# One block of engine programs for three stages, with semaphores at their borders

## The chip, the cores and the metric

The kernel runs on one core of a Trainium2 chip. A core has five engines with an instruction stream each: TensorE (PE, matmuls and weight loads), VectorE (DVE), ScalarE (ACT), GpSimd (POOL) and SyncE (SP, which here issues every DMA). They run side by side and meet only at semaphores. The metric is the device time of one execution in microseconds, lower is better, as the median of several runs.

## What is computed

Three layers in a row, on 4 batches of 768 tokens with 384 features:

```python
# 1: gated linear recurrence over time, 8 heads of 48
cur = u * kt (outer) vt
y[t] = rt @ (state + cur);  state = wt * state + kt (outer) vt
# 2: hidden layer with a convolution of three taps over time
h = relu(x @ w_in);  out = (h * sigmoid(conv3(h))) @ w_out
# 3: four attention experts with causal softmax, each token weighs the top two
ye = softmax(scale * q @ k.T) @ v @ wo[e];  out += weight[e] * ye
```

Each layer reads the whole output of the one before: the middle one as `x_dram`, the last as `z_dram`, both in device memory with features as rows.

## The kernel before, in words

Three functions, called in order, are the three stages.

- `recurrence` (L255) takes the time axis in N = 24 chunks of 128 tokens (6 in each batch). PE forms the scores, the state and the outputs of a chunk; DVE scales and masks; ACT builds diagonals and copies the outputs out of PSUM (`take_y`, L494); POOL forms products; SP loads and stores. In its last chunks it already prepares the middle stage: the input x of batch 0 is loaded, ACT makes its high part (`first_x_hi`, L138) and DVE its low part (`first_x_lo`, L142), and the weights are split into high and low parts too (`split_w_hi`, L125; `split_w_lo`, L131: 5 of 6 slices).
- `hidden` (L803) walks over the 4 batches; the batches are a loop on each engine with the first, and on most the last, written out. In a batch there are 8 slices of 128 hidden features. `make_h` (L1014) is 2 x 9 matmuls for a slice, one group of 9 for each half of the tokens, into PSUM banks 6 and 7. ACT rectifies each half (L889), multiplies by the middle tap (L894), DVE adds the two outer taps (L969), ACT takes the sigmoid (L899), DVE gates (L975), ACT and DVE split the result into high (L904) and low parts (L979), and `add_z` (L1026) adds the slice to the output in banks 0 to 5, with 54 matmuls in a slice-pair of `make_h` and `add_z`. PE runs two slices of `make_h` ahead (LAG = 2). In the last batch it also does the first two projections of the attention.
- `attention` (L1056) does the rest of the projections first (`rows[0][2:]`: two query/key groups and six value groups into banks 6 and 7), then the softmax steps, in an order that the lists `rows` write out for every engine alike.

Each stage opens a block (`nc.Block()`, L321, L838, L1185) and hands it one program for each engine. At the end of a block every engine runs dry and waits for all the others; then all begin the programs of the next block. So there are two inner borders at which all five engines meet. Two things stand just behind the first border: on ACT, a one-element sigmoid (L938), ahead of which the program has a load of ScalarE's function table, and which waits for POOL's two memsets of the edges of `h` (L868, L869); on DVE, the sixth `split_w_lo` (L1000). Just ahead of the second border ACT and DVE copy the last z out of banks 0 to 5 (L952, L1010) and SP issues its store (L850).

Of the kernel before, what the change touches and what calls it, by code (L numbers as in the profile page):

```python
# [16 lines left out]
class Scope:  # L17


    def __init__(self, nc, ctx, stage, side="left"):  # L20
        self.nc, self.ctx, self.stage, self.side = nc, ctx, stage, side

    def sb(self, name, shape, dt=F32):
        return self.ctx.enter_context(self.nc.sbuf_tensor(f"{self.stage}_{name}", shape, dt, side=self.side))

    def sem(self, name):
        return self.ctx.enter_context(self.nc.semaphore(f"{self.stage}_{name}"))

    def banks(self):
        ps = self.ctx.enter_context(self.nc.psum_tensor(f"{self.stage}_ps", [P, 8 * 512], F32))  # L30
# [53 lines left out]
class HiddenInputs:  # L84


    def __init__(self, nc, ctx, raw, w_in, conv_w, w_out, n_tokens):
        self.args = w_in, conv_w, w_out
        scope = Scope(nc, ctx, "hidw")
        F, FF = w_in.shape  # L90
        FT, NF = F // P, FF // P
        self.FT, self.FF, self.S = FT, FF, n_tokens
        self.N_IN = FT * FF
        self.raw = raw
        self.raw_in = self.raw[:, 0:self.N_IN].rearrange("p (t n) -> p t n", t=FT)
        self.raw_out = self.raw[:, self.N_IN:].rearrange("p (t n) -> p t n", t=NF)
        self.conv_rows = scope.sb("conv_rows", [conv_w.shape[0] * NF, P])
        self.conv_sb = scope.sb("conv_sb", [P, conv_w.shape[0] * NF])
        self.w_hi = scope.sb("w_hi", [P, 2 * self.N_IN], F32R)
        self.w_lo = scope.sb("w_lo", [P, 2 * self.N_IN], F32R)  # L100
        self.x_place, self.x_bytes = nc.sbuf_base, 3 * FT * n_tokens * 4
        self.x_t = scope.sb("x_t", [P, FT, n_tokens])
        self.x_hi = scope.sb("x_hi", [P, FT, n_tokens], F32R)
        self.x_lo = scope.sb("x_lo", [P, FT, n_tokens], F32R)
        self.s_in, self.s_conv, self.s_out = scope.sem("s_in"), scope.sem("s_conv"), scope.sem("s_out")
        self.s_x = [scope.sem(f"s_x{t}") for t in range(FT)]
        self.w_split_hi, self.w_split = scope.sem("w_split_hi"), scope.sem("w_split")
        self.x_hi_ready, self.x_split, self.conv_ready = scope.sem("x_hi_ready"), scope.sem("x_split"), scope.sem("conv_ready")
        self.x_stored = [scope.sem(f"x_stored{n}") for n in range(2)]

    def load(self, sp, n):
        w_in, conv_w, w_out = self.args
# [35 lines left out]
class AttentionInputs:  # L148


    def __init__(self, nc, ctx, raw, S, w_gate, wq, wk, wv, wo):
        self.args = w_gate, wq, wk, wv, wo
        scope = Scope(nc, ctx, "attw", "right")
# [12 lines left out]
        self.loaded, self.N_LOADED = sem("loaded"), 16 * (3 * E + 2)  # L166
        self.s_z = [sem(f"s_z{t}") for t in range(self.FT)]
        self.z_stored, self.z_hi_ready, self.z_lo_ready = sem("z_stored"), sem("z_hi_ready"), sem("z_lo_ready")
        self.w_split_hi, self.w_split = sem("w_split_hi"), sem("w_split")
        self.c_zero, self.c_ready = sem("c_zero"), sem("c_ready")  # L170
        self.cuts = [self.N * n // 3 for n in range(4)]
        self.q_hi, self.q_lo = sb("q_hi", [P, E // 2, S], F32R), sb("q_lo", [P, E // 2, S], F32R)
        self.k_hi, self.k_lo = sb("k_hi", [P, E // 2, S], F32R), sb("k_lo", [P, E // 2, S], F32R)
        self.scale = float(HD) ** -0.5
        self.half = S // 2
        self.x_psum, self.x_hi, self.x_lo = sem("x_psum"), sem("x_hi"), sem("x_lo")
# [23 lines left out]
    def constants(self, nc, pool):  # L200
        G = nc.gpsimd
        G.memset(self.ident[:], 0.0).then_inc(self.c_zero, 1)
        G.memset(self.tie[:], 1.0).then_inc(self.c_zero, 1)
        G.memset(self.negmask[:], 0.0).then_inc(self.c_zero, 1)
        pool.wait_ge(self.c_zero, 3)
# [46 lines left out]
                             ALU.subtract).then_inc(self.z_lo_ready, 1)  # L252


def recurrence(nc, w_img, kr_img, v_img, u_img, x_dram, following):  # L255

    NB, _, NP, HT = w_img.shape
    B, F, S = x_dram.shape  # L260
# [4 lines left out]
    N = B * C  # L265
# [6 lines left out]
    FT, NF = following.FT, following.FF // P  # L272
    FIRST_HI = CONV_AT = N // 2

    with ExitStack() as ctx:  # L275
        scope = Scope(nc, ctx, "rec")
        sb, sem = scope.sb, scope.sem
        ps, bank = scope.banks()
        ident = sb("ident", [P, P])
# [37 lines left out]
        ks_psum, ks_ready = sem("ks_psum"), sem("ks_ready")  # L317
        bont_psum, bont_ready, bon_psum, bon_ready = sem("bont_psum"), sem("bont_ready"), sem("bon_psum"), sem("bon_ready")
        kv_psum, st_ready = sem("kv_psum"), sem("st_ready")
        y_psum, y_taken = sem("y_psum"), sem("y_taken")  # L320
        block = ctx.enter_context(nc.Block())  # L321
        KS = NP * (P - 16)

        def step(i):
# [475 lines left out]
                    turn_k(i + 2)  # L800


def hidden(nc, x_dram, inputs, z_dram, following):  # L803

# [4 lines left out]
    B, F, S = x_dram.shape  # L809
    FT = F // P  # L810
    FF = inputs.FF
    NF = FF // P
# [2 lines left out]
    LAG = 2  # L815

    with ExitStack() as ctx:
        scope = Scope(nc, ctx, "hid")
# [13 lines left out]
        s_x, x_hi_ready, x_split, w_split = inputs.s_x, inputs.x_hi_ready, inputs.x_split, inputs.w_split  # L832
# [1 line left out]
        h_psum, h_ready = sem("h_psum"), sem("h_ready")  # L834
        cv1, cv2, cv_ready, sig_ready, gated = sem("cv1"), sem("cv2"), sem("cv_ready"), sem("sig_ready"), sem("gated")
        g_hi_ready, g_split, g_used = sem("g_hi_ready"), sem("g_split"), sem("g_used")
        z_ready, z_taken, z_stored = sem("z_ready"), sem("z_taken"), following.z_stored
        block = ctx.enter_context(nc.Block())  # L838

        def last_z(engine, n):  # L840

# [23 lines left out]
        @block.gpsimd  # L865
        def _(pool):
            G = nc.gpsimd
            G.memset(h[:, :, 0:1], 0.0).then_inc(c_zero, 1)  # L868
            G.memset(h[:, :, S + 1:S + 2], 0.0).then_inc(c_zero, 1)  # L869
            following.constants(nc, pool)  # L870

        @block.scalar
# [140 lines left out]
        def _(pe):  # L1013
            def make_h(b, f):  # L1014
                cols = slice(P * (f % NF), P * (f % NF + 1))
                for half in range(2):
                    tokens = slice(HALF * half, HALF * (half + 1))
                    wait(pe, h_ready, 2 * (NF * b + f) + half - 1)
                    for t in range(FT):
                        if f % NF == 0:  # L1020
                            wait(pe, x_split, FT * (2 * (b + f // NF) + half) + t + 1)
                        m = product(nc, bank[NZ + half][:, 0:HALF], (in_hi[:, t, cols], in_lo[:, t, cols]),
                                    (x_hi[:, t, tokens], x_lo[:, t, tokens]), t == 0, t == FT - 1)
                    m.then_inc(h_psum, 1)
# [28 lines left out]
            each_batch_last(pe, B, batch)  # L1053


def attention(nc, z_dram, inputs, out):  # L1056

    B, F, S = z_dram.shape
    FT = F // P
    C = S // P  # L1060
    E, _, HD = inputs.args[1].shape
# [84 lines left out]
        return (b * NEP + ep) * (C // 2) + pr  # L1146

    with ExitStack() as ctx:
        scope = Scope(nc, ctx, "att")
# [32 lines left out]
        den_ready, rden_ready, a_scaled = sem("den_ready"), sem("rden_ready"), sem("a_scaled")  # L1182
        at_psum, at_by_act, at_by_dve = sem("at_psum"), sem("at_by_act"), sem("at_by_dve")
        stored = [sem("stored0"), sem("stored1")]
        block = ctx.enter_context(nc.Block())  # L1185

        def score_tile(i, e):

# [115 lines left out]
        def _(dve):  # L1304
# [84 lines left out]
            def take_turned(t, part):  # L1389
                i, un = t % C, t // 2  # L1390
                for n, (lo, hi) in turn_part(i, part):
                    q = turned[t] + n
                    if q % 2 == 1:
                        dve.wait_ge(at_psum, q + 1)
                        if un >= NAT:
                            dve.wait_ge(x_psum, number[("o", un - NAT)] + 1)
                        V.tensor_copy(at[:, un % NAT, lo:hi, P * (i % 2):P * (i % 2 + 1)],  # L1397
                                      bank[5][:, 0:P * (hi - lo)].rearrange("p (n s) -> p n s", s=P)).then_inc(at_by_dve, 1)

            for g in rows[0][2:]:  # L1400
                take(g)
            weigh_experts(0)
            for t in range(NT + LAG_V):
# [15 lines left out]
                b, ep, i = place(t)  # L1419
# [6 lines left out]
        def _(pe):  # L1426
# [69 lines left out]
            def turn_a(t, part):  # L1496
                i = t % C
                pe.wait_ge(a_scaled, 2 * t + 2)
                for n, (lo, hi) in turn_part(i, part):
# [6 lines left out]
                                                a[:, t % NA, e, P * j:P * (j + 1)], ident[:])  # L1506
                    m.then_inc(at_psum, 1)

            for g in rows[0][2:]:
                group(g)  # L1510
            for t in range(NT + LAG_V):
                weigh, first, second = rows[t + 1]
                if t < NT:
                    scores(t)
                for g in weigh:
                    group(g)
                if LAG <= t < NT + LAG:
# [63 lines left out]
```

## Time and profile before

| | us |
|---|---|
| median of 3 runs | 619.87 |
| the runs | 619.76, 619.87, 623.04 |
| the profiled execution, its time | 623.09 |
| its span from first to last instruction | 621.4 |
| PE busy | 571.0 (92% of the span) |
| DVE busy | 429.5 (69%) |
| ACT busy | 357.5 (58%) |
| POOL busy | 105.6 (17%) |
| mean granted clock of TensorE | 0.983 |

The timeline names each instruction by engine and line, with its start and duration from the start of the span; in brackets stands how long its engine had been idle and who ended that. A row with x16 merges sixteen in a row. The view of windows gives, for each stretch, how busy the engines were (with instruction counts) and the clock that TensorE was granted: 1.00 is 2.4 GHz and 0.50 is 1.2 GHz. The profiled execution has its recurrence from 0 to 152 us, the hidden layer to 365 us, the attention to the end.

### The profile page before, as it was taken

Reading aid. Unit: us, or ns where it says so; the run is one execution under the profiler, and the core shown is the slowest. Engines: PE = TensorE matmul, PEld = TensorE weight load, DVE = VectorE, ACT = ScalarE, POOL = GpSimd, SP = SyncE. Lnnn points to the kernel's source line nnn. Section 1 sums busy time; section 2 is a strip of 40 time slices with the busy share of each in tenths; the row PEclk is TensorE's granted clock in tenths of the full one; section 3 lists DMA queues with packets and bytes.
Section 4 is the critical chain, followed back from the end, with each engine's and each line's share of the span. In section 5 each row is a group of like instructions: output and inputs, shape, how many; then the busy total and the mean of one; then the engine's idle time right before and its main releaser. Section 6 shows DMA issues by size and latency. Waiting matters only on the chain. (4 is left out here: it accounts for less than half of the span.)

```text
span 621.4 us, 11965 instructions
## 1 busy us (share of the span) xinstructions
PE 571.0 (92%) x4633; PEld 504.0 (81%) x4633; DVE 429.5 (69%) x759; ACT 357.5 (58%) x820; POOL 105.6 (17%) x142
## 2 busy tenths in 40 slices
PE   1799898998999999999999988998999899989887
PEld 1588777787999999999999987787888788878665
DVE  6989999968567656766767835666756575656653
ACT  2557778865556655665677545644554455453541
POOL 1412222101000000000000002422332233222330
PEclk9999999969999999999999998999999999999989
DMA  8729999233600040040030040200020000001002
GB/s 360 265 57 210 264 252 249 98 113 77 180 0 1 9 145 1 1 152 0 0 120 33 1 153 1 77 1 27 27 102 1 26 34 20 1 26 39 14 1 77
DMA packets 22280, 49.96 MB, mean 80 GB/s; under 512 B 6908, under 2 KB 14484, under 8 KB 21332
## 3 DMA queue, kind: packets, MB, share of 16 engines
q1 hardware_dynamic: 22228, 49.24, 26.3%
q8 instruction: 35, 0.57, 0.4%
q14 instruction: 17, 0.14, 0.1%
HBM read 35.08 MB, written 14.16 MB: 79 GB/s over the span
## 5 line engine op out<-in xcount | busy, mean ns | idle before, releaser
L1218 POOL TENSOR_SCALAR att_a<-att_a,att_rden,att_gate 128x128 f32<-128x128 f32 (+5 forms) x96 | 73.2, 772 | 378.8 <-DVE att_rden L1387 378.8
L1265 ACT ACTIVATE att_a<-att_ps,att_nmax 128x128 f32<-128x128 f32 (+5 forms) x96 | 60.0, 630 | 80.1 <-DVE att_nmax L1380 60.2
L969 DVE SCALAR_TENSOR_TENSOR hid_cv<-hid_h,hidw_conv_sb,hid_cv 128x768 f32<-128x768 f32 x64 | 64.9, 1015 | 6.3 <-ACT hid_cv L894 5.2
L73 PE MATMUL hid_ps<-hidw_x_lo,hidw_w_hi 128*128 128x384 f32 x192 | 65.4, 341 | 2.9 <-DVEq L275 1.9
L73 PE MATMUL hid_ps<-hid_g_lo,hidw_w_hi 128*128 128x384 f32 x192 | 65.3, 340 | 1.5 <-DVE hid_g_lo L979 1.4
L74 PE MATMUL hid_ps<-hidw_x_hi,hidw_w_lo 128*128 128x384 f32 x192 | 64.9, 338 | 0.0
L75 PE MATMUL hid_ps<-hidw_x_hi,hidw_w_hi 128*128 128x384 f32 x192 | 64.8, 338 | 0.0
L74 PE MATMUL hid_ps<-hid_g_hi,hidw_w_lo 128*128 128x384 f32 x192 | 64.5, 336 | 0.0
L75 PE MATMUL hid_ps<-hid_g_hi,hidw_w_hi 128*128 128x384 f32 x192 | 64.5, 336 | 0.0
L1380 DVE TENSOR_REDUCE att_nmax<-att_ps 128x1 f32<-128x128 f32 (+5 forms) x96 | 55.2, 616 | 12.4 <-PE att_ps L1491 11.5
L491 ACT ACTIVATE rec_a_t<-rec_ident,rec_bon 128x128 f32<-128x128 f32 x192 | 58.6, 390 | 0.7
L889 ACT ACTIVATE hid_h<-hid_ps 128x384 f32<-128x384 f32 x64 | 31.2, 497 | 42.9 <-PE hid_ps L75 42.8
L1505 PE MATMUL att_ps<-attw_ident,att_a 128*128 128x128 f32 x336 | 50.8, 285 | 2.5 <-POOL att_a L1218 1.0
L975 DVE TENSOR_TENSOR hid_g<-hid_h,hid_cv 128x768 f32<-128x768 f32 x32 | 30.7, 959 | 31.6 <-ACT hid_cv L899 31.4
L979 DVE TENSOR_TENSOR hid_g_lo<-hid_g,hid_g_hi 128x768 fp32r<-128x768 f32 x32 | 30.6, 957 | 27.4 <-ACT hid_g_hi L904 27.3
L1505 PEld LDWEIGHTS att_ps<-attw_ident,att_a 128*128 128x128 f32 x336 | 37.1, 143 | 13.9 <-issue 10.3
L1464 PE MATMUL att_ps<-att_at,att_vg 128*64 128x256 f32 (+1 forms) x384 | 42.3, 363 | 0.8 <-DVE att_o_sb L1363 0.8
L444 POOL TENSOR_TENSOR rec_rk<-rec_kr 128x512 f32<-128x512 f32 x21 | 28.2, 1351 | 86.0 <-DVE rec_st L638 58.1
L904 ACT ACTIVATE hid_g_hi<-hid_g 128x768 fp32r<-128x768 f32 x32 | 27.1, 847 | 23.0 <-DVE hid_g L975 22.7
L73 PEld LDWEIGHTS hid_ps<-hidw_x_lo,hidw_w_hi 128*128 128x128 f32 x192 | 36.6, 190 | 4.1 <-issue 2.8
L73 PEld LDWEIGHTS hid_ps<-hid_g_lo,hidw_w_hi 128*128 128x128 f32 x192 | 36.0, 188 | 3.8 <-DVE hid_g_lo L979 3.1
L1464 PEld LDWEIGHTS att_ps<-att_at,att_vg 128*64 128x64 f32 x384 | 26.0, 138 | 16.1 <-issue 2.6
(177 smaller groups left out, 1346.5 us busy)
## 6 DMA issues: line engine op xcount, KB each, us to landing
rec_kr<-in_kr_img SPq DMA_DIRECT2D x4, 1536.0 KB, 12.8
rec_v_n<-in_v_img SPq DMA_DIRECT2D x8, 576.0 KB, 11.0
rec_kr<-in_kr_img SPq DMA_DIRECT2D x8, 576.0 KB, 10.3
x_features<-rec_x_p SPq DMA_DIRECT2D x16, 288.0 KB, 7.9
hidw_x_t<-x_features SPq DMA_DIRECT2D x12, 384.0 KB, 5.2
z_features<-hid_z_t SPq DMA_DIRECT2D x4, 1152.0 KB, 5.2
raw<-z_features SPq DMA_DIRECT2D x12, 384.0 KB, 4.0
out_y<-att_o_sb SPq DMA_DIRECT2D x24, 192.0 KB, 1.9
```

Source lines behind the costliest of these rows:

```text
L73: nc.tensor.matmul(dst, xh, yl, start=start, stop=False, skip_group_check=True)
L74: nc.tensor.matmul(dst, xl, yh, start=False, stop=False, skip_group_check=True)
L75: return nc.tensor.matmul(dst, xh, yh, start=False, stop=stop, skip_group_check=True)
L491: A.activation(a_t[:, i % NA, h % 2, h // 2], ident[:], ACT.Copy, scale=bon[:, hb % 2, c, h:h + 1]).then_inc(diag_ready, 1)
L889: A.activation(h[:, f % 2, 1 + HALF * half:1 + HALF * (half + 1)], bank[NZ + half][:, 0:HALF], ACT.Relu).then_inc(h_ready, 1)
L969: V.scalar_tensor_tensor(out=cv[:, f % 2, :], in0=h[:, f % 2, 2 * side:2 * side + S], scalar=conv_sb[:, 2 * NF * side + f % NF:2 * NF * si ...
L975: V.tensor_tensor(g[:, f % 2, :], h[:, f % 2, 1:S + 1], cv[:, f % 2, :], ALU.mult).then_inc(gated, 1)
L1218: G.tensor_scalar(probs, probs, rden[:, t % STEPS, e:e + 1], gate[:, b % 2, 2 * ep + e, i:i + 1], ALU.mult, ALU.mult).then_inc(a_scaled, 1)
L1265: A.activation(a[:, t % NA, e, 0:n], ps[:, start:start + n], ACT.Exp, bias=nmax[:, t % STEPS, e:e + 1], accum_out=den[:, t % STEPS, e:e + ...
L1380: V.tensor_reduce(nmax[:, t % STEPS, e:e + 1], ps[:, start:start + n], AX_X, ALU.max, negate=True).then_inc(nmax_ready, 1)
L1464: m = mm(dst[HD * e:HD * (e + 1), first:2 * P], vg[:, b % 2, j, cols], at[:, slot, 2 * j + e, first:2 * P], start=(j == 0), stop=(j == 2 * ...
L1505: m = nc.tensor.transpose(bank[4 + q % 2][:, P * (x - lo):P * (x - lo + 1)], a[:, t % NA, e, P * j:P * (j + 1)], ident[:])
```

## The change

One block is opened around all three stages, and each stage appends its engine programs to it. An engine goes on to its program of the next stage as soon as its own is at an end. Semaphores live as long as the block; three of them (`y_psum`, `y_taken`, `z_taken`) move to where two stages can see them. Waits are added where a stage's first steps rely on the other engines' last steps:

- POOL waits for all 24 chunks in `y_psum` and `y_taken` before it clears the edges of `h`, and for all stores of x before it makes the attention's constants.
- PE waits in the first `make_h` for each third of x (both halves at once) and for the weight slice with it.
- PE waits ahead of the attention's first groups for the attention's split weights, and ahead of its first scores for the constants and for the last z to be out of PSUM. DVE waits for the constants.

```diff
 class HiddenInputs:
+        self.y_psum, self.y_taken = scope.sem("y_psum"), scope.sem("y_taken")
 class AttentionInputs:
+        self.z_taken = sem("z_taken")
-def recurrence(nc, w_img, kr_img, v_img, u_img, x_dram, following):
+def recurrence(nc, block, sems, w_img, kr_img, v_img, u_img, x_dram, following):
-        y_psum, y_taken = sem("y_psum"), sem("y_taken")
-        block = ctx.enter_context(nc.Block())
+        y_psum, y_taken = following.y_psum, following.y_taken
+        following.chunks = N
-def hidden(nc, x_dram, inputs, z_dram, following):
+def hidden(nc, block, sems, x_dram, inputs, z_dram, following):
-        z_ready, z_taken, z_stored = sem("z_ready"), sem("z_taken"), following.z_stored
-        block = ctx.enter_context(nc.Block())
+        z_ready, z_taken, z_stored = sem("z_ready"), following.z_taken, following.z_stored
         def _(pool):
             G = nc.gpsimd
+            pool.wait_ge(inputs.y_psum, inputs.chunks)
+            pool.wait_ge(inputs.y_taken, inputs.chunks)
             G.memset(h[:, :, 0:1], 0.0).then_inc(c_zero, 1)
             G.memset(h[:, :, S + 1:S + 2], 0.0).then_inc(c_zero, 1)
+            for n in range(2):
+                pool.wait_ge(inputs.x_stored[n], 32 * B)
             following.constants(nc, pool)
                     for t in range(FT):
-                        if f % NF == 0:
+                        if isinstance(b, int) and b == 0 and f == 0:
+                            pe.wait_ge(x_split, 2 * t + 2)
+                            pe.wait_ge(w_split, t + 1)
+                        elif f % NF == 0:
                             wait(pe, x_split, FT * (2 * (b + f // NF) + half) + t + 1)
-def attention(nc, z_dram, inputs, out):
+def attention(nc, block, sems, z_dram, inputs, out):
-        block = ctx.enter_context(nc.Block())
+            dve.wait_ge(inputs.c_ready, 4)
             for g in rows[0][2:]:
                 take(g)
             weigh_experts(0)
+            pe.wait_ge(inputs.w_split, 3)
             for g in rows[0][2:]:
                 group(g)
+            pe.wait_ge(inputs.c_ready, 4)
+            pe.wait_ge(inputs.z_taken, 2 * FT * B)
             for t in range(NT + LAG_V):
-    with ExitStack() as ctx:
+    with ExitStack() as sems, ExitStack() as ctx:
+        block = sems.enter_context(nc.Block())
```

## Rows read from the trace of the kernel before

**Rows 1.** The page: PE's busy time, and its clock in 40 equal slices.

```profile
PE 571.0 (92%) x4633; PEld 504.0 (81%) x4633; DVE 429.5 (69%) x759; ACT 357.5 (58%) x820; POOL 105.6 (17%) x142
PEclk9999999969999999999999998999999999999989
```

**Rows 2.** Timeline of PE at the first border: start, us, instruction, idle before it.

```profile
149.83 1.09 PE L776 MATMUL rec_ps<-rec_a_t,rec_v_n 128*64 128x128 f32 x16
152.84 0.66 PE L73 MATMUL hid_ps<-hidw_x_lo,hidw_w_hi 128*128 128x384 f32 x1 [1.92 <-DVEq L275]
153.29 0.52 PE L74 MATMUL hid_ps<-hidw_x_hi,hidw_w_lo 128*128 128x384 f32 x1
...
156.17 0.35 PE L74 MATMUL hid_ps<-hidw_x_hi,hidw_w_lo 128*128 128x384 f32 x1
156.35 0.34 PE L75 MATMUL hid_ps<-hidw_x_hi,hidw_w_hi 128*128 128x384 f32 x1
```

**Rows 3.** Windows: stretch, length, busy PE, PEld, DVE, ACT, POOL, clock, DMA.

```profile
126.00:136.00 10.00, 10.00 (x91) 9.08 (x92) 6.12 (x9) 5.04 (x17) 0.00 (x0) 0.52 0.41 138
150.00:152.75 2.75, 0.92 (x16) 0.68 (x14) 2.24 (x2) 0.60 (x1) 0.00 (x0) 1.00 0.11 27
152.75:156.16 3.41, 3.33 (x10) 3.36 (x11) 1.22 (x1) 1.56 (x3) 1.95 (x9) 0.50 0.62 153
156.16:163.66 7.50, 7.50 (x44) 7.50 (x44) 3.00 (x3) 4.90 (x8) 0.00 (x0) 1.00 0.88 244
200.00:300.00 100.00, 99.20 (x565) 97.46 (x564) 66.08 (x74) 62.96 (x101) 0.00 (x0) 1.00 0.13 48
360.00:365.39 5.39, 3.04 (x18) 2.75 (x17) 2.83 (x5) 2.73 (x6) 0.00 (x0) 1.00 0.05 22
590.00:610.00 20.00, 16.93 (x131) 12.71 (x127) 10.83 (x25) 9.41 (x24) 6.49 (x8) 0.91 0.06 20
```

**Rows 4.** Timelines of the other engines at the first border: ACT, DVE, POOL, SP.

```profile
150.97 0.60 ACT L499 ACTIVATE rec_x_p<-rec_ps 128x512 f32<-128x512 f32 x1 [1.45 <-PE rec_ps L776]
152.79 1.28 ACT L938 ACT_TABLE_LOAD   x1 [1.23 <-DVEq L275]
...
148.17 1.80 DVE L144 TENSOR_TENSOR hidw_x_lo<-hidw_x_t,hidw_x_hi 128x768 fp32r<-128x768 f32 x2
149.89 2.35 DVE L135 TENSOR_TENSOR hidw_w_lo<-raw,hidw_w_hi 128x1024 fp32r<-128x1024 f32 x2
...
152.79 0.10 POOL L868 MEMSET hid_h<- 128x2 f32 x1 [35.58 <-POOLq L275]
...
140.94 11.45 SPq L377 DMA_DIRECT2D x_features<-rec_x_p  x4
```

**Rows 5.** Timelines of ACT, DVE and PE: the hidden layer's first slice.

```profile
157.79 0.49 ACT L889 ACTIVATE hid_h<-hid_ps 128x384 f32<-128x384 f32 x1 [1.21 <-PE hid_ps L75]
...
159.29 2.07 DVE L969 SCALAR_TENSOR_TENSOR hid_cv<-hid_h,hidw_conv_sb,hid_cv 128x768 f32<-128x768 f32 x2 [5.20 <-ACT hid_cv L894]
...
165.16 0.45 PE L73 MATMUL hid_ps<-hid_g_lo,hidw_w_hi 128*128 128x384 f32 x1 [1.16 <-DVE hid_g_lo L979]
```

**Rows 6.** Timeline of PE at the second border.

```profile
362.70 0.34 PE L75 MATMUL hid_ps<-hid_g_hi,hidw_w_hi 128*128 128x384 f32 x1
365.39 0.41 PE L73 MATMUL att_ps<-attw_z_lo,attw_w_hi 128*128 128x384 f32 x1 [2.35 <-PEq L817]
365.65 0.34 PE L74 MATMUL att_ps<-attw_z_hi,attw_w_lo 128*128 128x384 f32 x1
```

**Rows 7.** Timelines of DVE, SP and ACT at the second border.

```profile
361.54 1.23 DVE L242 TENSOR_TENSOR attw_w_lo<-raw,attw_w_hi 128x1028 fp32r<-128x1028 f32 x1 [1.34 <-ACT attw_w_hi L237]
362.69 1.48 DVE L1010 COPY hid_z_t<-hid_ps 128x384 f32<-128x384 f32 x3
...
364.19 0.40 SPq L850 DMA_DIRECT2D z_features<-hid_z_t  x1
...
367.25 0.49 ACT L1244 ACTIVATE attw_q_hi<-att_ps 128x384 fp32r<-128x384 f32 x1 [4.20 <-PE att_ps L75]
```

More of the change, by code:

```diff
@@ L17, with __init__ @@
 class Scope:
-    def __init__(self, nc, ctx, stage, side="left"):
-        self.nc, self.ctx, self.stage, self.side = nc, ctx, stage, side
+    def __init__(self, nc, ctx, stage, sems, side="left"):
+        self.nc, self.ctx, self.stage, self.sems, self.side = nc, ctx, stage, sems, side
     def sb(self, name, shape, dt=F32):
@@ L26, in sem @@
     def sem(self, name):
-        return self.ctx.enter_context(self.nc.semaphore(f"{self.stage}_{name}"))
+        return self.sems.enter_context(self.nc.semaphore(f"{self.stage}_{name}"))
     def banks(self):
@@ L84, with __init__ @@
 class HiddenInputs:
-    def __init__(self, nc, ctx, raw, w_in, conv_w, w_out, n_tokens):
+    def __init__(self, nc, ctx, sems, raw, w_in, conv_w, w_out, n_tokens):
         self.args = w_in, conv_w, w_out
-        scope = Scope(nc, ctx, "hidw")
+        scope = Scope(nc, ctx, "hidw", sems)
         F, FF = w_in.shape
@@ L148, with __init__ @@
 class AttentionInputs:
-    def __init__(self, nc, ctx, raw, S, w_gate, wq, wk, wv, wo):
+    def __init__(self, nc, ctx, sems, raw, S, w_gate, wq, wk, wv, wo):
         self.args = w_gate, wq, wk, wv, wo
-        scope = Scope(nc, ctx, "attw", "right")
+        scope = Scope(nc, ctx, "attw", sems, "right")
         sb, sem = scope.sb, scope.sem
@@ L275, in recurrence @@
     with ExitStack() as ctx:
-        scope = Scope(nc, ctx, "rec")
+        scope = Scope(nc, ctx, "rec", sems)
         sb, sem = scope.sb, scope.sem
@@ L817, in hidden @@
     with ExitStack() as ctx:
-        scope = Scope(nc, ctx, "hid")
+        scope = Scope(nc, ctx, "hid", sems)
         sb, sem = scope.sb, scope.sem
@@ L1148, in attention @@
     with ExitStack() as ctx:
-        scope = Scope(nc, ctx, "att")
+        scope = Scope(nc, ctx, "att", sems)
         sb, sem = scope.sb, scope.sem
@@ L1570 @@
     out = nc.dram_tensor("out_y", (batch, seq, heads * dim), F32, kind="ExternalOutput").ap()
-    with ExitStack() as ctx:
+    with ExitStack() as sems, ExitStack() as ctx:
+        block = sems.enter_context(nc.Block())
         raw = ctx.enter_context(nc.sbuf_tensor("raw", [P, 2 * w_in.shape[0] * w_in.shape[1] // P], F32))
         with ExitStack() as hidden_ctx:
-            hidden_inputs = HiddenInputs(nc, hidden_ctx, raw, w_in, conv_w, w_out, seq)
-            recurrence(nc, w_img, kr_img, v_img, u_img, x_dram, hidden_inputs)
-            attention_inputs = AttentionInputs(nc, ctx, raw, seq, w_gate, wq, wk, wv, wo)
-            hidden(nc, x_dram, hidden_inputs, z_dram, attention_inputs)
-        attention(nc, z_dram, attention_inputs, out)
+            hidden_inputs = HiddenInputs(nc, hidden_ctx, sems, raw, w_in, conv_w, w_out, seq)
+            recurrence(nc, block, sems, w_img, kr_img, v_img, u_img, x_dram, hidden_inputs)
+            attention_inputs = AttentionInputs(nc, ctx, sems, raw, seq, w_gate, wq, wk, wv, wo)
+            hidden(nc, block, sems, x_dram, hidden_inputs, z_dram, attention_inputs)
+        attention(nc, block, sems, z_dram, attention_inputs, out)
     result = run_bass_kernel_spmd(nc, [arrays], core_ids=[0])
```

## The prediction

> **What bounds the kernel now.** I read the page first: PE is busy 92% of the span, DVE 69% [rows 1]. Such a mean hides where PE rests, so the second view is the windows. In the body of the hidden layer PE is busy 99.20 of 100 us [rows 3]: this stage is PE's alone, and whatever makes it begin earlier by some time makes it end earlier by the same time. The attention is a chain that passes between PE, ACT and DVE, but it starts from PE's first projections, so it moves as a whole with them. Third, the timeline around the two borders. At the first, PE's last recurrence matmuls end at 149.83 + 1.09 = 150.92, and the first of the hidden layer starts at 152.84 after 1.92 us idle [rows 2]. At the second its last matmul ends at 362.70 + 0.34 = 363.04 and the attention's first starts at 365.39, 2.35 us idle [rows 6]. The reader is to see who is last at each: at the first border SP's issue of the last two stores, which ends at 140.94 + 11.45 = 152.39 [rows 4]; at the second SP's store of z, which ends at 364.59 and waited for DVE's last copies, done at 364.17 [rows 7]. PE needs neither result for its first matmuls.
>
> Fourth, the clock. From 152.75 to 156.16 TensorE was granted 0.50, the 1.2 GHz level; before and after it had 1.00 [rows 3]. In this stretch matmuls follow each other at 0.32 us, behind it at 0.17 to 0.18 [rows 2].
>
> **First border, part by part.** Removed: the meeting of all engines. PE's new waits are for x and the first three weight slices. DVE's last low parts of x end at 148.17 + 1.80 = 149.97, before PE's own end at 150.92, and the weight slices that the waits name were split before that (the DVE row at 149.89 is already slices 3 and 4) [rows 2, 4]. So these waits cost nothing; their spare time is 0.95 us. PE's idle 1.92 us goes.
>
> What is late next is ACT. Its last copy of y ends at 150.97 + 0.60 = 151.57; then come the table load of 1.28 us and the one-element sigmoid of some 0.2 us. POOL's memsets wait for that copy now and take 0.10 us each. If the table load starts at once, ACT is ready near 153.05; if it had to stay behind POOL, near 153.3 [rows 4]. The result that matters is the second half of the first slice: PE's 18th matmul, which before ended just ahead of ACT's row at 157.79 [rows 5]. From 150.95 at full clock it ends at 150.95 + 17 x 0.1735 + 0.33 = 154.23. ACT is there 0.9 us earlier, so the load is hidden by PE's 18 matmuls; were this cover gone, up to 1.28 us would show. DVE does its sixth weight slice from 152.24 to 153.5 and is free long before the taps at about 155.8 (159.29 less 3.5) [rows 4, 5]. The chain then repeats what it did, up to PE's first `add_z`, which started at 165.16 [rows 5]: it would start near 161.7 if the clock stays up, near 163.2 if it does not.
>
> POOL's further wait, for the stores of x, stands ahead of the constants only; nothing else is queued on POOL until the first softmax step after 380 us. SP has no new wait: its last stores, loads of x for batch 1 and attention weights leave when they did, and need not move, since they are wanted tens of us later. The DMAs that it moves past: none.
>
> **The clock term.** In the profiled execution the first `make_h` ran 10 steps at 0.32 us instead of 0.17: from the second matmul (153.29) to the twelfth (156.35) 3.06 us against 10 x 0.1735 = 1.74, and 0.2 more in the first, together 1.5 us [rows 2]. It followed PE's rest of 1.92 us. After the longer rest of 2.35 us at the second border the clock stayed at 1.00 [rows 3, 6]. One of two such rests had its fall, so in other executions it need not be there, and the profiled one is 623.09 - 619.87 = 3.2 us above the median. With no rest PE has no cause here for a fall. Bounds of this term against the median: 0 and 1.5 us; I take 0.5, nearer to the lower end, since the median is of executions quicker than the profiled one.
>
> The Trainium skill, page "TensorE: Matmul & The Clock Gate", section "What's actually happening", says that the half clock is the state of rest and that activity releases it. The first border's rows agree, the second's do not show it after a longer rest; by the rule alone both borders would have paid, and the gain would be about 1.5 us larger than mine against the median.
>
> **Second border.** PE's new wait for the third slice of the attention's weights is met at 361.54 + 1.23 = 362.77, 0.27 us before PE's own end at 363.04 [rows 6, 7]: covered, thinly. Banks 6 and 7 are free by then. The waits for the constants and for the last z (364.17) stand behind eight groups of matmuls, some 10 us later, and so cost nothing. ACT's first copy, at 367.25 behind PE's nine matmuls, moves to about 364.9; ACT ended its own last z copy and DVE is done at 364.17 [rows 7]. So 2.35 us go, with no clock term, as it stood at 1.00. SP may issue the next load of z up to 0.76 us earlier (365.35 against 364.59), which nobody waits for.
>
> **What may be left of each rest.** From below: 0, and PE even gains the refill of its pipeline, since its matmuls start 0.17 us apart within a stream, while between 362.70 and 365.65 two starts take 2.95 us, 2.60 more than in a stream [rows 6]; likewise 0.1 to 0.3 at the first border. From above: the steps between SP's last issue and the other engines' first, with nothing left to wait for, took 0.40 us at the first (152.39 to 152.79) [rows 4] and 0.80 at the second (364.59 to 365.39) [rows 6, 7]; they are the price of meeting, of the jump to another program, or of both. I take the idle as it stands, 1.92 + 2.35 = 4.3, and 0.2 for the refill: 4.5.
>
> **Sum.** Against the profiled execution: 4.5 + 1.5 = 6.0, so 623.09 - 6.0 = 617.1. Against the median: 4.5 + 0.5 = 5.0, so 619.87 - 5.0 = 614.9.
>
> **The rivals.**
> 1. *The jump stays.* Each engine still goes from one program to another inside the block, and 0.40 to 0.80 us of both rests may belong to that, leaving PE 1.2 us idle in sum, with a cold refill of 0.2 to 0.5 for each. Gain 5.0 - 1.2 - 1.0 = 2.8 at its full price: 617.1; range 616.3 to 617.9. Against it: PE's 0.80 us of idle in 100 us of the hidden layer, which holds two returns of its loop [rows 3]. The Trainium skill, page "Runtime: NRT & Kernel Launch", section "Instruction fetch mechanics", says that a taken branch to instructions outside those already fetched stalls the engine until they arrive. No row here shows such a stall apart from the barrier.
> 2. *The gain is there, but another fall of the clock hides part of it.* The runs of before lie at 619.8 and 623.0, 3.2 apart with nothing changed. If most runs of the changed kernel fall in the upper kind: 614.9 + 3.2 = 618.1, range 617.0 to 619.5.
> 3. *Slower.* The attention now begins 4 to 6 us earlier against whatever decides the clock, and PE rests there often. In the last 20 us of softmax the clock averaged 0.91, so 3.6 us of 20 were at half level [rows 3]; the recurrence had 10 us at 0.52 [rows 3]. Each microsecond at 0.50 costs PE up to half a microsecond. The kernel is slower than before from 10 us more of half clock on, and beyond 0.5% slower from (5.0 + 3.1) x 2 = 16 us on: some 623.5. Against it: new rests on PE are not made, and only two are removed.
> 4. *ACT takes PE's place at the first border*, if the table load or POOL's added waits end late. It needs ACT to be over 0.9 us later than worked out; then each further microsecond goes off the gain. It falls in the lower gains of rival 1.
>
> **How the numbers follow.** Forecast (613.2 to 616.3): 0.70. Rivals 1 and 4: 0.13. Rival 2: 0.13. Rival 3: 0.04. The predicted time is the forecast's 614.9. The range runs from 613.0 (2.6 + 2.3 of idle and refill, 1.5 of clock, and a little) to 618.3, which takes in rival 1 and most of rival 2. Half a percent is 3.1 us, about what a measurement can tell from no change: faster means below 616.8, which holds the forecast and a third of rivals 1 and 4 together: 0.76. Within: 0.20. Slower: 0.04.
>
> **What would show it.** In the new trace PE should pass from L776 to the first matmul of the hidden layer, and from the last of `add_z` to the attention's first, with less than 0.3 us idle; the clock at the first border should stay 1.00; ACT's table load should start near 151.6 and its second rectify near 154.3; the first `add_z` should start 3.3 to 3.6 us earlier, the attention 5.7 to 6.1 earlier, and the rest unchanged in length. A rest of 0.4 to 0.8 us at a border would be rival 1. A last instruction that moves by less than the attention's start would be rival 2 or 3, with more time at 0.50 in the attention. The forecast would be wrong if PE's first matmuls waited for something the rows do not name.

## The result and the profile after

The changed kernel takes 614.56 us, the median of 7 runs (614.29 to 618.74); the kernel before took 620.50 in the same comparison (7 runs, 619.76 to 625.04). The ratio is 0.9908 with a 95% interval of 0.9881 to 0.9936, so it is faster beyond half a percent. The prediction was 614.9, range 613.0 to 618.3; it was reckoned from the first three runs of before, whose median of 619.87 lies 0.63 below that of the seven. The profiled execution took 617.61 us, 5.48 less than the one of before, with a span of 615.9 against 621.4.

The first border, on PE's timeline of the changed kernel (start, us, instruction, idle before it):

```profile
150.53 1.09 PE L778 MATMUL rec_ps<-rec_a_t,rec_v_n 128*64 128x128 f32 x16
151.55 0.44 PE L73 MATMUL hid_ps<-hidw_x_lo,hidw_w_hi 128*128 128x384 f32 x1
151.83 0.34 PE L74 MATMUL hid_ps<-hidw_x_hi,hidw_w_lo 128*128 128x384 f32 x1
...
154.78 0.33 PE L73 MATMUL hid_ps<-hidw_x_lo,hidw_w_hi 128*128 128x384 f32 x1
...
162.35 0.44 PE L73 MATMUL hid_ps<-hid_g_lo,hidw_w_hi 128*128 128x384 f32 x1 [1.16 <-DVE hid_g_lo L984]
```

PE's last recurrence matmul ends at 151.62 and the first of the hidden layer has started at 151.55: no bracket, no rest, where [rows 2] had 1.92 us. The first `add_z` starts 10.73 us after the recurrence's end; before it was 165.16 - 150.92 = 14.24 [rows 2, 5]. The border thus gives 3.51 us. A window of the same stretch shows the clock:

```profile
151.55:155.00 3.45, 3.45 (x22) 3.45 (x21) 2.54 (x3) 2.48 (x5) 0.14 (x2) 1.00 0.51 116
```

It stays at 1.00, the 2.4 GHz level, with 22 matmuls in 3.45 us, the last two of the recurrence among them, where [rows 3] had 10 in 3.41 us at 0.50. The other engines there, on the changed kernel's timelines of ACT and POOL:

```profile
152.29 1.28 ACT L943 ACT_TABLE_LOAD   x1
153.69 0.47 ACT L894 ACTIVATE hid_h<-hid_ps 128x384 f32<-128x384 f32 x1
154.98 0.49 ACT L894 ACTIVATE hid_h<-hid_ps 128x384 f32<-128x384 f32 x1 [0.82 <-PE hid_ps L75]
...
152.39 0.10 POOL L871 MEMSET hid_h<- 128x2 f32 x1 [34.69 <-ACT rec_x_p L501]
```

The table load does start ahead of POOL's memsets, and before its second rectify ACT waits 0.82 us for PE's 18th matmul: the load is covered. The second border, on the timelines of PE, DVE, SP and ACT:

```profile
359.84 0.34 PE L75 MATMUL hid_ps<-hid_g_hi,hidw_w_hi 128*128 128x384 f32 x1
360.02 0.39 PE L73 MATMUL att_ps<-attw_z_lo,attw_w_hi 128*128 128x384 f32 x1
...
358.68 1.23 DVE L244 TENSOR_TENSOR attw_w_lo<-raw,attw_w_hi 128x1028 fp32r<-128x1028 f32 x1 [1.34 <-ACT attw_w_hi L239]
...
361.33 0.40 SPq L851 DMA_DIRECT2D z_features<-hid_z_t  x1
...
373.78 0.37 ACT L1272 ACTIVATE att_a<-att_ps,att_nmax 128x128 f32<-128x128 f32 x1 [1.38 <-DVE att_nmax L1387]
```

From the last start of the hidden layer to the first of the attention pass 0.18 us, against 2.69 in [rows 6]: 2.51 us gained. The attention's weights are ready at 359.91, 0.27 us ahead of PE's end at 360.18, and SP's store of z, which all engines used to wait for, now lies behind PE's first matmuls. The last row, the first exponential pass, comes 373.78 - 360.02 = 13.76 us after the attention's first matmul. In the kernel before, ACT's timeline has it at 379.20, 13.81 us after 365.39 [rows 6]:

```profile
379.20 0.37 ACT L1265 ACTIVATE att_a<-att_ps,att_nmax 128x128 f32<-128x128 f32 x1 [1.39 <-DVE att_nmax L1380]
```

The whole difference of the two spans, by parts: the recurrence ended 0.70 us later (151.62 against 150.92), the first border gave 3.51, the hidden layer from its first `add_z` to its last matmul is the same (197.49 and 197.54), the second border gave 2.51, and the attention from its first matmul to the end is 255.9 against 256.0. So -0.70 + 3.51 + 0.05 + 2.51 + 0.10 = 5.5 us. The 0.70 us of the recurrence are not the change's: executions of one kernel differ in it by several microseconds, as the last section shows. So in what follows the borders are read in traces, from one step to the next, and the medians only beside that.

### The profile page after: what moved, and what is told of

The parts are those of the page before. It is cut to its first block, busy times and chain, and to the rows that moved or that the text cites. A ratio compares the mean times of both kernels' runs of the same rounds, so it can differ in the third digit from the quotient of the medians.

```text
span 615.9 us, 11954 instructions
## 1 busy us (share of the span) xinstructions
PE 569.4 (92%) x4633; PEld 502.9 (82%) x4633; DVE 429.6 (70%) x759; ACT 357.1 (58%) x820; POOL 106.1 (17%) x142
## 4 chain that ended last, share of the span: by engine, by line
PE 57%; DVE 11%; ACT 10%; issue 3%; ACTq 0%; DVEq 0%
PE hid_ps L73 10%; PE hid_ps L75 9%; PE hid_ps L74 9%; PE att_ps L1472 6%; ACT att_a L1272 6%; PE att_ps L1513 5%; PE att_ps L1499 4%; PE att_ps L73 3%; PE att_ps L74 3%; PE att_ps L75 3%; DVE att_nmax L1387 2%; PE rec_ps L778 1%; PE rec_ps L773 1%; PE rec_ps L692 1%; PE att_ps L1491 1%
## 5 line engine op out<-in xcount | busy, mean ns | idle before, releaser
L894 ACT ACTIVATE hid_h<-hid_ps 128x384 f32<-128x384 f32 x64 | 31.1, 496 | 40.6 <-PE hid_ps L75 40.6
L909 ACT ACTIVATE hid_g_hi<-hid_g 128x768 fp32r<-128x768 f32 x32 | 27.1, 846 | 23.0 <-DVE hid_g L980 22.7
```

What stands on the lines that cost most here:

```text
L894: A.activation(h[:, f % 2, 1 + HALF * half:1 + HALF * (half + 1)], bank[NZ + half][:, 0:HALF], ACT.Relu).then_inc(h_ready, 1)
```

## The experiments

All edits are to the changed kernel; only in G the kernel before is run again, as it is.

### A. Is it the borders: the changed kernel again

> The changed kernel as it is, once more, beside the runs that put one border back. Theory (the gain is PE's two rests and the half clock behind the first): 614.3 to 614.7 us in most runs, PE idle under 0.1 us at both borders, the first add_z 10.8 us after the recurrence's last matmul ends, clock 1.00 through the first border. If the gain came from a luckier state of the chip and not from the borders, this and the two kernels with one border each would come out alike.

Median 615.13 us of 6 (614.42 to 618.43), before 620.82 of 25; three of the six are at 614.4 to 614.7, where most were expected. In its trace the first `add_z` starts 161.11 - 150.37 = 10.74 us after the recurrence's end, and the attention 0.18 us after the hidden layer's last start: the same to 0.01 us.

### B. The first border put back

```diff
-        block = sems.enter_context(nc.Block())
+        first = ExitStack()
+        block = first.enter_context(nc.Block())
             recurrence(...)
+            first.close()
+            block = sems.enter_context(nc.Block())
```

> The block ends after the recurrence and a new one begins, so that all engines meet at the first border again; the second border stays as changed. Theory: 2.0 us more than the changed kernel for PE's rest, 3.5 us where the clock falls behind it, so 616.5 to 618.0; the trace shows PE idle 1.9 us at the first border, nothing at the second. Rival (the first border's cost is the clock alone, the rest is hidden by the later wait for the first add_z): under 0.5 us more when the clock stays at 1.00.

Median 618.63 us of 12, above the 616.5 to 618.0 expected, but in two heaps: 6 runs from 615.31 to 615.73 and 6 from 621.52 to 622.76. The median lies between them and says little. The trace is of the upper heap:

```profile
149.89 1.09 PE L778 MATMUL rec_ps<-rec_a_t,rec_v_n 128*64 128x128 f32 x16
153.05 0.66 PE L73 MATMUL hid_ps<-hidw_x_lo,hidw_w_hi 128*128 128x384 f32 x1 [2.06 <-DVEq L1589]
165.28 0.45 PE L73 MATMUL hid_ps<-hid_g_lo,hidw_w_hi 128*128 128x384 f32 x1 [1.16 <-DVE hid_g_lo L984]
```

The rest is back with 2.06 us, and the first `add_z` is 14.30 us behind the recurrence's end, 3.57 more than in the changed kernel. A second trace was taken to see the rest without a fall of the clock:

> The kernel with the first border put back, in another profiled execution, to see the rest of 1.9 to 2.1 us once more. Theory (the rest and not chance brings the fall of the clock, but only when it lies in the wrong place): the first add_z 14.3 us after the recurrence's end with a fall, 12.7 to 12.8 without. If it is 14.3 again at full clock, the clock was not what the 1.5 us were.

615.39 us, one run. PE's timeline of this second trace:

```profile
146.34 1.09 PE L778 MATMUL rec_ps<-rec_a_t,rec_v_n 128*64 128x128 f32 x16
149.50 0.41 PE L73 MATMUL hid_ps<-hidw_x_lo,hidw_w_hi 128*128 128x384 f32 x1 [2.06 <-DVEq L1589]
160.29 0.45 PE L73 MATMUL hid_ps<-hid_g_lo,hidw_w_hi 128*128 128x384 f32 x1 [1.16 <-DVE hid_g_lo L984]
```

The same rest of 2.06 us, and now 160.29 - 147.43 = 12.86: 2.13 us more than the changed kernel, which is the rest and nothing else. The first matmul takes 0.41 us here and 0.66 there. So in both traces the rest costs 2.1 us, and in the first the fall of the clock behind it costs 1.4 us more (14.30 - 12.86). The rival that the rest is hidden by the later wait for `add_z` falls: in both traces that wait is 1.16 us, as in the changed kernel.

### C. The second border put back

The same edit, with `first.close()` and the new block behind `hidden(...)`.

> Only the second border is put back: all engines meet between the hidden layer and the attention. Theory: 2.5 us more than the changed kernel, 616.8 to 617.2, with PE idle about 2.3 us there and a granted clock that stays at 1.00 or costs up to 1.5 us more where it falls. With the kernel that puts the first border back the two losses add up to the whole gain, 5.5 to 6.0 us. Rival (the attention's chain of PE, ACT and DVE has slack at its start that swallows part of the rest): under 1.5 us.

Median 619.00 us of 12 (615.37 to 622.88), again widely spread: a larger loss than the 616.8 to 617.2 expected and than the trace gives. The timelines of PE and ACT:

```profile
362.19 0.41 PE L73 MATMUL att_ps<-attw_z_lo,attw_w_hi 128*128 128x384 f32 x1 [2.14 <-PEq L1591]
...
376.00 0.37 ACT L1272 ACTIVATE att_a<-att_ps,att_nmax 128x128 f32<-128x128 f32 x1 [1.39 <-DVE att_nmax L1387]
```

PE rests 2.14 us and starts 2.48 us after the hidden layer's last start, 2.30 more than in the changed kernel. From this matmul to the first exponential pass it takes 376.00 - 362.19 = 13.81 us, as in the kernel before: the attention's start has no slack that swallows the rest. The medians of B and C lose 3.5 and 3.9 us, 7.4 together, against a gain of 5.7: they do not add up. The traces do at the borders, 2.13 and 2.30 us without a fall there, 4.43 of the 4.5. How often each kernel's clock falls, and where, isn't settled by these runs.

### D. Is it PE's rest, or the meeting of all engines

```diff
+            pe.wait_ge(inputs.c_ready, 4)
+            pe.wait_ge(inputs.z_taken, 2 * FT * B)
             for g in rows[0][2:]:
                 group(g)
-            pe.wait_ge(inputs.c_ready, 4)
-            pe.wait_ge(inputs.z_taken, 2 * FT * B)
```

> The changed kernel with PE's waits for the constants and for the last z out of PSUM moved ahead of the attention's first groups; no engine meets another otherwise. The last z was out 1.3 us after PE's last matmul ends. Theory (only PE's rest counts, not the meeting): PE idle 1.3 to 1.5 us at the second border and 1.5 us more than the changed kernel, 616.0. Rival (what the second border costs is the meeting of all engines and the jump): no more than 0.3 us.

Median 615.75 us of 8 (614.53 to 620.41).

```profile
361.63 0.41 PE L73 MATMUL att_ps<-attw_z_lo,attw_w_hi 128*128 128x384 f32 x1 [1.38 <-DVE hid_z_t L1015]
```

One wait of PE, no meeting, and PE rests 1.38 us; the attention starts 1.72 us after the hidden layer's last start in place of 0.18, so 1.54 later, as expected. With the meeting, in C, it was 2.30 later for a rest of 2.14: in both the start moves by PE's rest and 0.16 us, so the meeting as such adds nothing at this border. The median is only 0.6 above that of the changed kernel, and the fastest runs are alike, 614.53 and 614.42; G shows where such a loss can go.

At the first border the same with two lengths, PE waiting ahead of its first `make_h` for POOL's memsets (`pe.wait_ge(c_zero, 2)`), or for all stores of x (`pe.wait_ge(inputs.x_stored[n], 32 * B)` for both):

> The changed kernel with one more wait on PE ahead of the hidden layer: for POOL's two memsets, which end 0.9 us after PE's last recurrence matmul. Theory (PE's rest passes to the end one to one): PE idle 0.9 to 1.1 us at the first border, about 1.0 us more in all, 615.5; clock at 1.00 unless the shorter rest is enough for a fall, then 2.5 us more. Rival (ACT's table load sets the pace, PE has slack): no change.

> The same with a long rest: PE waits for all stores of x, which land 4.9 us after its last recurrence matmul. Theory: PE idle 4.9 us, the clock at 0.50 behind it in every execution, 4.9 + 1.5 = 6.4 us more than the changed kernel, 621.0. If a fall of the clock does not come of the rest: 4.9 us, 619.5.

The first has a median of 616.99 us of 10 (614.34 to 619.87), above the 615.5 expected, the second 621.22 of 10 (620.94 to 624.80), where 621.0 was expected. The two kernels' timelines of PE:

```profile
149.73 1.09 PE L778 MATMUL rec_ps<-rec_a_t,rec_v_n 128*64 128x128 f32 x16
151.78 0.44 PE L73 MATMUL hid_ps<-hidw_x_lo,hidw_w_hi 128*128 128x384 f32 x1 [0.95 <-POOL hid_h L872]
162.71 0.45 PE L73 MATMUL hid_ps<-hid_g_lo,hidw_w_hi 128*128 128x384 f32 x1 [1.28 <-DVE hid_g_lo L984]
```

```profile
147.14 1.09 PE L778 MATMUL rec_ps<-rec_a_t,rec_v_n 128*64 128x128 f32 x16
153.27 0.66 PE L73 MATMUL hid_ps<-hidw_x_lo,hidw_w_hi 128*128 128x384 f32 x1 [5.03 <-issue]
165.59 0.44 PE L73 MATMUL hid_ps<-hid_g_lo,hidw_w_hi 128*128 128x384 f32 x1 [1.17 <-DVE hid_g_lo L984]
```

A rest of 0.95 us gives 162.71 - 150.82 = 11.89, which is 1.16 more than the changed kernel, with the first matmul at 0.44 us. A rest of 5.03 us gives 165.59 - 148.23 = 17.36, which is 6.63 more: 5.1 of rest and 1.5 of half clock; windows of that kernel show the clock (stretch, length, busy PE, PEld, DVE, ACT, POOL, clock, DMA):

```profile
154.00:156.00 2.00, 2.00 (x8) 2.00 (x8) 0.00 (x0) 0.00 (x0) 0.78 (x4) 0.50 0.85 272
157.00:160.00 3.00, 3.00 (x19) 3.00 (x18) 0.28 (x1) 1.68 (x4) 0.00 (x0) 1.00 1.06 269
```

### E. How much of ACT's work the first border covers

```diff
             A.activation(g[0:1, 0, 0:1], inputs.conv_sb[0:1, 0:1], ACT.Sigmoid)
+            for dst in (cv[:, 1, :], g[:, 1, :], z_t[:, 0, :]):
+                A.activation(dst, w_hi[:, 0:S].bitcast(F32), ACT.Copy)
```

> The changed kernel with three copies of 128x768 (0.8 us each) added on ACT behind its one-element sigmoid at the first border, as if the table load were 2.4 us longer. Theory (ACT had 0.8 us to spare between its two first rectifies): 1.6 us more, 616.1. Rival (ACT already sets the pace at the border): 2.4 us more. Rival (ACT is hidden altogether): nothing.

Median 618.14 us of 10 (614.87 to 620.73), which does not measure 1.6 us. The trace does, on PE's timeline:

```profile
146.09 1.09 PE L778 MATMUL rec_ps<-rec_a_t,rec_v_n 128*64 128x128 f32 x16
151.97 0.44 PE L73 MATMUL hid_ps<-hidw_x_lo,hidw_w_hi 128*128 128x384 f32 x1 [1.47 <-ACT hid_h L894]
159.54 0.44 PE L73 MATMUL hid_ps<-hid_g_lo,hidw_w_hi 128*128 128x384 f32 x1 [1.06 <-DVE hid_g_lo L986]
```

159.54 - 147.18 = 12.36, so 1.63 us more than the changed kernel for 3 copies started 0.74 us apart, which put off ACT's first rectify by 2.21 us: 0.58 of it was covered, the rest shows. The row at 151.97 says where. It is PE's 19th matmul, the first of the second slice, and it waits for ACT's first rectify to empty bank 6. With the matmuls 0.1735 us apart it would have come at 150.34; it comes 1.63 us later, the whole loss. In the changed kernel ACT's first rectify ends at 153.69 + 0.47 = 154.16 and the 19th matmul comes at 154.78, 0.6 us later and without idle before it. So Rival 4 is real, but begins only beyond 0.6 us, and at the first rectify. The 1.6 us expected came out by two errors against each other: the copies cost 2.21 us and not 2.4, and the slack was 0.58 and not the 0.8 in front of the second rectify.

### F. Can the first slice's chain be shorter

The first tap is done by halves: the tap's first half stands between the two rectifies.

```diff
-            rectify(0, 0)
-            middle_tap(0, 0)
+            for half in range(2):
+                wait(act, h_psum, half + 1)
+                A.activation(h[:, 0, 1 + HALF * half:1 + HALF * (half + 1)], bank[NZ + half][:, 0:HALF],
+                             ACT.Relu).then_inc(h_ready, 1)
+                wait(act, h_ready, half + 1)
+                m = A.activation(cv[:, 0, HALF * half:HALF * (half + 1)], h[:, 0, 1 + HALF * half:1 + HALF * (half + 1)],
+                                 ACT.Copy, scale=conv_sb[:, NF:NF + 1])
+            m.then_inc(cv1, 1)
```

> The changed kernel with the first slice's middle tap done in two halves, the first ahead of the second rectify, so that the chain to the first add_z is shorter by one half of the tap. Theory (this chain sets when PE's first add_z starts): 0.45 us less, 614.1. Rival (the start is PE's): no change.

Median 614.49 us of 4, the same as the changed kernel; the first `add_z` is 158.09 - 147.47 = 10.62 behind the recurrence's end, 0.11 us gained and not 0.45. ACT's timeline says why:

```profile
153.94 0.49 ACT L894 ACTIVATE hid_h<-hid_ps 128x384 f32<-128x384 f32 x1 [1.07 <-PE hid_ps L75]
154.33 0.84 ACT L904 ACTIVATE hid_cv<-hid_cv 128x768 f32<-128x768 f32 x1
```

The first sigmoid (L904) stands on ACT behind the second slice's second rectify (L894), which waits 1.07 us for PE. So the sigmoid was put ahead of that rectify too:

> The kernel with the first tap by halves, and besides the first sigmoid ahead of the second slice's second rectify on ACT, so that it no longer waits for PE's 36th matmul. Theory (the two together shorten the chain to the first add_z): first add_z 10.35 us after the recurrence's end in place of 10.62 with halves alone and 10.74 in the changed kernel, 0.4 us less in all, 614.2. Rival (PE's third make_h then waits for the later rectify and takes it back): no change.

Median 617.61 us of 8 (614.52 to 618.82), in the trace 162.46 - 151.76 = 10.70, nothing gained:

```profile
158.49 0.85 ACT L904 ACTIVATE hid_cv<-hid_cv 128x768 f32<-128x768 f32 x1 [1.32 <-DVE hid_cv L984]
159.24 0.47 ACT L954 ACTIVATE hid_h<-hid_ps 128x384 f32<-128x384 f32 x1
159.74 0.94 ACT L899 ACTIVATE hid_cv<-hid_h,hidw_conv_sb 128x768 f32<-128x768 f32 x1
160.59 0.83 ACT L909 ACTIVATE hid_g_hi<-hid_g 128x768 fp32r<-128x768 f32 x1
```

The postponed rectify and the second tap now stand ahead of the split of the gated slice (L909), and it starts without idle before it: ACT has become the bound of this stretch. The sigmoid itself comes only 0.13 us earlier than with the halves alone (158.49 - 151.76 = 6.73 against 154.33 - 147.47 = 6.86), since it now waits for DVE's taps. No version here beats the changed kernel.

### G. Both kernels once more, for the clock

> The kernel before in another profiled execution. Theory (the steps at the borders are fixed, and executions of one kernel differ by where the clock falls in the recurrence and the attention): recurrence to border 1.9 us of rest and border 2 2.35 us of rest again, hidden layer 197.5 us from the first add_z; recurrence between 147 and 152 us, attention between 255.6 and 258.1 us. Rival (executions differ at the borders): another rest there.

> The changed kernel in another profiled execution. Theory: no rest of PE at the borders, clock 1.00 through both, the first add_z 10.7 us after the recurrence's end, all other differences in the recurrence and the attention and with falls of the clock there.

619.80 and 614.65 us. The kernel before, on the timelines of PE and ACT:

```profile
146.15 1.09 PE L776 MATMUL rec_ps<-rec_a_t,rec_v_n 128*64 128x128 f32 x16
149.16 0.41 PE L73 MATMUL hid_ps<-hidw_x_lo,hidw_w_hi 128*128 128x384 f32 x1 [1.92 <-DVEq L275]
159.95 0.45 PE L73 MATMUL hid_ps<-hid_g_lo,hidw_w_hi 128*128 128x384 f32 x1 [1.16 <-DVE hid_g_lo L979]
360.20 0.57 PE L73 MATMUL att_ps<-attw_z_lo,attw_w_hi 128*128 128x384 f32 x1 [2.35 <-PEq L817]
...
375.54 0.37 ACT L1265 ACTIVATE att_a<-att_ps,att_nmax 128x128 f32<-128x128 f32 x1 [1.39 <-DVE att_nmax L1380]
```

and its windows behind the two borders (stretch, length, busy PE, PEld, DVE, ACT, POOL, clock, DMA):

```profile
149.00:152.00 3.00, 2.84 (x16) 2.87 (x17) 1.23 (x1) 1.98 (x3) 1.96 (x9) 1.00 0.74 180
360.20:363.70 3.50, 3.50 (x11) 3.50 (x12) 0.00 (x0) 0.34 (x1) 0.00 (x0) 0.51 0.99 325
```

Both rests are what they were, 1.92 and 2.35 us. But the clock stays at 1.00 behind the first one and falls to half behind the second, just the other way round than in [rows 3]. The first `add_z` comes 12.71 us after the recurrence's end (14.24 there), and from the attention's first matmul to the first exponential pass 375.54 - 360.20 = 15.34 us (13.81 there): each fall costs 1.5 us, and each of these two executions had one of them. The changed kernel beside it:

```profile
146.21 1.09 PE L778 MATMUL rec_ps<-rec_a_t,rec_v_n 128*64 128x128 f32 x16
158.03 0.44 PE L73 MATMUL hid_ps<-hid_g_lo,hidw_w_hi 128*128 128x384 f32 x1 [1.16 <-DVE hid_g_lo L984]
355.68 0.38 PE L73 MATMUL att_ps<-attw_z_lo,attw_w_hi 128*128 128x384 f32 x1
```

Here the recurrences are alike (147.24 and 147.30). The attention starts at 355.68 against 360.20, 4.52 us earlier: 1.98 at the first border, 2.51 at the second. The spans differ by 5.15, not by 4.52 and the 1.53 of the border's fall: the attention takes 618.1 - 360.20 = 257.9 us with the 1.53 in it, 612.9 - 355.68 = 257.2 without. It has falls of its own, and where one lies decides what it costs. The window of one fall and two exponential passes on ACT's timeline, from this trace of the changed kernel:

```profile
380.45:383.86 3.41, 3.41 (x23) 2.37 (x20) 2.64 (x4) 1.41 (x3) 1.81 (x2) 0.50 0.32 87
...
382.45 0.79 ACT L1272 ACTIVATE att_a<-att_ps,att_nmax 128x640 f32<-128x640 f32 x1 [2.52 <-DVE att_nmax L1387]
388.22 0.90 ACT L1272 ACTIVATE att_a<-att_ps,att_nmax 128x768 f32<-128x768 f32 x1 [1.94 <-PE att_ps L1513]
```

and from the trace of E, whose attention starts at 357.30:

```profile
376.51:379.92 3.41, 3.34 (x12) 3.34 (x13) 2.54 (x7) 2.43 (x7) 1.60 (x3) 0.50 0.00 0
...
384.08 0.80 ACT L1274 ACTIVATE att_a<-att_ps,att_nmax 128x640 f32<-128x640 f32 x1 [2.53 <-PE att_ps L1515]
388.50 0.90 ACT L1274 ACTIVATE att_a<-att_ps,att_nmax 128x768 f32<-128x768 f32 x1 [1.61 <-PE att_ps L1515]
```

Both reach the first pass 26.8 us after their start, the second after 32.54 us in the changed kernel and 31.20 in E. A fall that begins 19.2 us after the attention's start cost nothing, one that begins after 24.8 us cost 1.34. In the traces of all runs here the two passes are 4.41 or 4.42 us apart where the fall begins 19 to 21 us after the attention's start (seven traces), and 5.43 to 6.54 us where it begins after 23 to 26 us (the other seven). So of the 1.62 us by which E's attention starts later only 0.3 is left at the end (613.2 against 612.9). A microsecond at a border is one at the attention's start, but not always one at the end. The fastest runs of D fit this: with 1.16 and 1.54 us more at a border they take 614.34 and 614.53 us, hardly more than the changed kernel's fastest, 614.29. The traces show where the falls lie, not what puts them there.

## Why the prediction was right, and the term that was not

- *PE's waits cost nothing at the first border, and its rest goes.* Right: 1.92 us of idle became none, with 0.07 us of overlap. The refill of the pipeline was taken as 0.2 us for both borders; measured are 1.92 + 0.07 = 1.99 (1.98 in G, where no fall lies at this border) and 2.51, together 4.50 us, where the sum said 4.5.
- *ACT is covered.* Right: table load directly behind its last copy (0.02 us), second rectify at 154.98, which is 154.3 with the recurrence 0.7 us later. The 0.9 us to spare was 0.82 there, but by luck: it left out ACT's first rectify (0.47 us) and counted on the later start of the table load. And it was the slack of the wrong step: E shows that the first thing to suffer is PE's 19th matmul, with about 0.6 us.
- *Second border: the wait for weights is covered by 0.27 us.* Right to 0.01; the waits behind the first groups cost nothing, since the attention's first exponential comes 373.78 - 360.02 = 13.76 us after its start, 13.81 before.
- *Other engines, SP and POOL.* Right: the hidden layer's body is 197.5 us in all traces, within 0.1 us. (It is 4 x 8 slices with 18 matmuls of `make_h` and 18 of `add_z` each, so 36 together and not the 54 named at the start.) POOL's constants came 4.1 us later than its memsets, and nobody waited.
- *The clock term.* This is the step that was mis-sized. I took 0.5 us of a range from 0 to 1.5, because one of the two rests in the one trace had no fall. The traces hold seven rests of 1.9 to 2.4 us. Three had a fall behind them: the first border of [rows 3], the second border of G, the first trace of B. Four had none: the second border of [rows 6], the first of G, the second trace of B, and C. So both executions of the kernel before that were traced held one fall, of 1.5 us each, and the changed kernel held none at its borders in its three. With 1.5 in place of 0.5 the sum is 6.0, so 614.5 from 620.5; the medians differ by 5.94. That the median has this 1.5 in it is argued from two traces and a difference of medians, not shown. The predicted gain of 5.0 was 0.94 short; that 614.9 still lies only 0.3 from 614.56 is luck, since it was reckoned from 619.87, which was 0.63 too low.
- *Both borders would pay.* The Trainium skill ("TensorE: Matmul & The Clock Gate", "What's actually happening") has the half clock as the state of rest, which activity releases; its table puts the fall behind an idle window, and that every rest would bring one was drawn too far. No trace shows a fall at both borders. The sum was wrong as well: two falls of 1.5 us make a gain of 4.5 + 3.0 = 7.5, which is 2.5 and not 1.5 more than my 5.0, and farther from the measured 5.94 than that was.
- *The attention moves as a whole, the rest keeps its length.* It missed, except between the two first traces (256.0 and 255.9 us): in all traces the attention's length goes from 255.6 to 258.1 us. At most 1.5 of this is a border's fall; 1.3 us come and go with the fall inside the attention (G).
- *Rival 1, the jump stays.* Fallen: 0.18 us between two starts is the pace of a stream. The 0.40 and 0.80 us went with the meeting. What was put against this rival is a little off: the 100 us of [rows 3] hold the entry of the loop and one return, and 0.7 of the 0.80 us idle are two waits of PE for DVE's low parts of x, so the jumps there cost 0.1 us at most.
- *Rival 2, more falls of the clock.* The changed kernel too has slower executions (617.61 and 618.74 among the seven), but so has the kernel before, up to 625.04, and the median of the changed one was not among them.
- *Rival 3, slower.* Not seen. The largest move of the attention's length in all traces is 2.4 us, and it needed some 8 (16 us at half clock).
- *Rival 4* begins beyond 0.6 us, as E shows, and did not occur.

## What to carry to other kernels

Where one engine bounds the stage behind it, as PE did here, a meeting of all engines costs that stage what this engine rests, and that is read in the trace: its idle at the border, the 0.1 to 0.2 us until its stream runs again, and the half clock behind it if there is one. What of it reaches the end depends on the stages that follow. Before it is taken away, list for each engine the result its first instruction needs and when that was ready; here PE needed results 0.95 and 0.27 us old, while the meeting waited for stores that none of the first instructions needed. The slack of another engine is read at each buffer it has to empty, too: ACT's was 0.82 us before its own next input, but 0.6 until PE wanted its bank. When executions of one kernel differ by more than the effect, compare stretches between two fixed steps in the traces, and the medians only after that.

## What the runs showed of the hardware that was not expected

The same rest of PE (1.92, 2.06 and 2.35 us) was followed by 3.4 us at half clock in some executions and by none in others of the same kernel; each such fall cost 1.4 to 1.5 us, since dense matmuls stood behind it. Rests of 0.95 and 1.38 us had none, one of 5.03 us had one, a single trace each.

Falls inside the recurrence can weigh more than those at the borders. The window from 120 us in the changed kernel's first trace:

```profile
120.00:140.00 20.00, 17.65 (x192) 15.03 (x194) 13.79 (x26) 13.80 (x41) 0.00 (x0) 0.74 0.39 120
```

and in its last:

```profile
120.00:140.00 20.00, 17.66 (x268) 14.84 (x264) 17.77 (x32) 17.81 (x52) 0.00 (x0) 1.00 0.47 139
```

Over this stretch only the first trace has a clock of 0.74, and there PE does 192 matmuls in 20 us where the other does 268, though it looks equally busy, 17.65 and 17.66 us. From 60 to 80 us both have 0.74. The recurrence ends at 151.62 in the one and at 147.30 in the other; the kernel before, with the later fall alone, ends it at 150.92 [rows 1 to 3], and with the earlier alone at 147.24 (G). So the later fall goes with about 4 us, as much as executions of either kernel commonly differ by, and the earlier one with less than 1 us. The change does not touch it, and what would keep the clock up there wasn't tried.
